# Two products of the states with the weights, moved to the head of their step

## The chip, the cores and the metric

The kernel runs on one core of a Trainium2 chip, as one launch. The metric is the time of an execution on the device in microseconds (us); the median of several executions is given. Engines are called as in the profile: PE (TensorE, matrix products), DVE (VectorE), ACT (ScalarE), POOL (GpSimd), SP (the queue that issues the transfers).

## What is computed

The attention of each of 8 batches and 8 heads works on 512 tokens `x` and 32 states, 64 wide, both ways; the result, 544 rows of 512 per batch, goes through two feed-forward layers.

```python
scores = scale * x @ state.T;   a  = softmax(scores);   xread = a @ state
scores2 = scale * state @ x.T;  a2 = softmax(scores2);  sread = a2 @ x
x = concatenate([xread, sread], tokens)          # (8*544, 8*64)
x = ((x @ w_a) * (x @ w_b)) @ w_out              # d_ff 1536
h = x @ w_in;  out = (h - tanh(h)) @ w_out2      # d_ff 2048
```

## The kernel before

All products are made in three matmuls of a high and a low half each (`split_product`, lines 26 to 28), so that fp32 precision is kept at the speed of the shorter type.

**First layer.** `xread` is never written out. Since it is `a @ state`, the kernel multiplies the states with the weights first: a tile "sw" is the product of the states of one pair of heads (for two batches at once) with 256 columns of `w_a` and of `w_b` (`state_weights`, three matmuls). Then "a" and "b" of a step are products of these tiles with the softmax columns `at` (`hidden`, six matmuls each; lines 510 to 534). A block is one batch (8 blocks of 512 tokens and a ninth of 256 rows, the read states), a step is 128 of the 1536 columns, so a block has 12 steps. In a step `n` ACT copies "a" out of its bank (`copy_a`), DVE multiplies with "b" (`multiply`), ACT rounds the product (`round_ab`), DVE subtracts for the low half (`low_ab`), and the output of step n-1 (`output`, four groups of three matmuls) is accumulated in four banks of their own. At step 1 of each block the accumulators of the block before become y1: ACT casts (`round_y1`, line 721), DVE subtracts (`low_y1`, line 939), SP stores (line 259).

**The states tiles.** A group of two blocks shares 24 tiles, 4 for each two steps. They are made two per step in steps 0 to 9 of an even block, two steps ahead of their use, and the first four of the next group in steps 10 and 11 of the odd block (`step_order`). Each is evicted in two halves: ACT casts (`round_sw`, lines 695 and 699), DVE subtracts (`low_sw`, line 921). An even step's "a" waits for all four tiles of its columns (`sw_low`). The weights of a tile come by two transfers into one of three stages (lines 253, 254) and are split by POOL (lines 370, 372) into one of three homes `wt`; tile v may be split when tile v-3 has been used.

**The ring of banks.** "a", "b", the tiles and the attention work share four PSUM banks in the order of the list `holders`: whoever claims a bank waits until the one four places earlier has been evicted.

**Attention work.** The next block's softmax is spread over the steps as `own`: four transposes of x (steps 0 to 3), scores (4, 5), transposes of a2 (6, 7), sums (8), turned sums (9). DVE's part of step 6 is `shift_tokens` (lines 850, 852), `invert_states` and `copy_a2t` (line 874). Block 0's own softmax stands ahead of all steps.

Each engine has its program written out by hand and works through it in order.

Of the kernel before, what the change touches and what calls it, by code (L numbers as in the profile page):

```python
# [22 lines left out]
def split_product(pe, out, weights, moving, first, last):  # L23

    (w_hi, w_lo), (m_hi, m_lo) = weights, moving
    pe.matmul(out, w_hi, m_hi, start=first, stop=False)  # L26
    pe.matmul(out, w_hi, m_lo, start=False, stop=False)  # L27
    return pe.matmul(out, w_lo, m_hi, start=False, stop=last)  # L28


def build(nc, x, state, w_a, w_b, w_out1, w_in2, w_out2, out):
# [35 lines left out]
    with ExitStack() as outer:  # L67
# [120 lines left out]
        def step_order(blk, f):  # L188

            g = blk // 2  # L190
            made = []
            if blk < B and blk % 2 == 0 and f < F1 - 2:
                made = [("sw", g * TILES + 4 * (f // 2 + 1) + 2 * (f % 2) + u) for u in range(2)]
            if blk < B - 1 and blk % 2 == 1 and f >= F1 - 2:
                made = [("sw", (g + 1) * TILES + 2 * (f - (F1 - 2)) + u) for u in range(2)]
            i = blk + 1
            own = []
            if i < B:
                if f == 0 and i % 2 == 0:
                    own.append(("prep", i // 2))  # L200
                if f < 4:
                    own.append(("xt", PAIRS * i + f))
                elif f < 6:
                    own.append(("st", QUADS * i + f - 4))
                elif f < 8:
                    own.append(("a2t", 2 * i + f - 6))
                elif f == 8:
                    own.append(("sr", i))
                elif f == 9:
                    own.append(("rt", i))  # L210
            return made, own

        holders = [("prep", 0)] + [("xt", p) for p in range(PAIRS)] + [("st", q) for q in range(QUADS)]
        holders += [("sw", t) for t in range(4)] + [("a2t", 0), ("a2t", 1), ("sr", 0), ("rt", 0)]
        for blk in range(B + 1):
            for f in range(F1):
                n = blk * F1 + f
                made, own = step_order(blk, f)
                holders += [("a", n)] + made[0:1] + [("b", n)] + made[1:2] + own
        holders += [("h", m) for m in range((B + 1) * F2)]  # L220
        place = {who: j for j, who in enumerate(holders)}

# [187 lines left out]
        def _(pe):  # L410
# [89 lines left out]
            def state_weights(t):  # L500

                g, pair = t // TILES, t % PAIRS
                ps = claim("sw", t)
                pe.wait_ge(w_ready, stage_no["t", t] + 1)
                pe.wait_ge(bdt_low, 3 * (g + 1))
                quad, half = pair // 2, pair % 2
                parts = [b[:, quad, half, :, :].rearrange("p s m -> p (s m)") for b in (bdth, bdtl)]
                split_product(pe, ps[:, :], parts, tile_home(t), True, True).then_inc(sw_mm, 1)

            def hidden(blk, f, which):  # L510
                n, width = blk * F1 + f, cols(blk)
                ps = claim("ab"[which], n)
                c, at_col = f // 2, which * 2 * P + (f % 2) * P
                if f == 0 and which == 0:
                    pe.wait_ge(at_low, blk + 1)
                if blk < B and blk % 2 == 0 and f % 2 == 0 and which == 0:
                    pe.wait_ge(sw_low, 2 * (blk // 2 * TILES + PAIRS * (c + 1)))
                if blk < B:
                    for quad in range(QUADS):
                        if blk % 2 == 0:  # L520
                            parts = [sw_even[:, c % 2, u, quad, at_col:at_col + P] for u in range(2)]
                        else:
                            parts = [sw_odd[:, c, u, quad, at_col:at_col + P] for u in range(2)]
                        mm = split_product(pe, ps[:, :], parts, [at[blk % 2][:, u, quad * S:(quad + 1) * S] for u in range(2)],
                                           quad == 0, quad == QUADS - 1)
                else:
                    for k in range(KC):
                        t = GROUPS * TILES + c * PAIRS + k
                        if f % 2 == 0 and which == 0:
                            pe.wait_ge(w_ready, stage_no["t", t] + 1)  # L530
                        parts = [w[:, at_col:at_col + P] for w in tile_home(t)]
                        mm = split_product(pe, ps[:, 0:width], parts, [at[0][:, u, k * TAIL:(k + 1) * TAIL] for u in range(2)],
                                           k == 0, k == KC - 1)
                mm.then_inc(b_mm if which else a_mm, 1)

            def output(n, ds):
                blk, f = n // F1, n % F1
                width = cols(blk)
                if ds[0] == 0:
                    pe.wait_ge(ab_low, n + 1)  # L540
                    if blk == 0:
                        pe.wait_ge(w_ready, stage_no["o", f] + 1)
                for d in ds:
                    if f == 0:
                        pe.wait_ge(y1_low, KC * (blk - 1) + d + 1) if blk else None
                    parts = [wo1[:, f, u, d * P:(d + 1) * P] for u in range(2)]
                    split_product(pe, acc[d][:, 0:width], parts, (abh[n % 2][:, 0:width], abl[n % 2][:, 0:width]),
                                  f == 0, f == F1 - 1).then_inc(y1_mm, 1)
# [27 lines left out]
            for blk in range(B + 1):  # L576
                for f in range(F1):
                    n = blk * F1 + f
                    made, own = step_order(blk, f)
                    hidden(blk, f, 0)  # L580
                    for _, t in made[0:1]:
                        state_weights(t)
                    hidden(blk, f, 1)
                    if n > 0:
                        output(n - 1, (0, 1))
                    for _, t in made[1:2]:
                        state_weights(t)
                    if n > 0:
                        output(n - 1, (2,))
                    for kind, v in own:  # L590
                        attend(kind, v)
                    if n > 0:
                        output(n - 1, (3,))
# [41 lines left out]
        def _(act):  # L635
# [65 lines left out]
            def copy_a(n):  # L701
                width = cols(n // F1)
                act.wait_ge(a_mm, n + 1)
                if n > 0:
                    act.wait_ge(ab_low, n)
                act.copy(ab[:, 0:width], bank("a", n)[:, 0:width]).then_inc(a_copied, 1)  # L706
# [46 lines left out]
            for blk in range(B + 1):  # L753
                for f in range(F1):
                    n = blk * F1 + f
                    made, own = step_order(blk, f)
                    copy_a(n)
                    for _, t in made[0:1]:
                        round_sw(t)
                    if f == 1 and blk > 0:  # L760
                        round_y1(blk - 1)
                    round_ab(n)
                    for _, t in made[1:2]:
                        round_sw(t)
                    for kind, v in own:
                        attend(kind, v)
                    if f == 7 and blk + 1 < B:
                        exp_tokens(blk + 1)
                    if f == 10 and blk + 1 < B:
                        round_at(blk + 1)  # L770
                    if f == 10 and blk == B - 1:
                        round_tail()
                    if blk == B and f >= 2 and f % 2 == 1:
                        round_w2(f // 2 - 1)
# [46 lines left out]
        def _(dve):  # L821
# [152 lines left out]
            for blk in range(B + 1):  # L974
                for f in range(F1):
                    n = blk * F1 + f
                    made, own = step_order(blk, f)
                    for _, t in made[0:1]:
                        low_sw(t)
                    if f == 1 and blk > 0:  # L980
                        low_y1(blk - 1)
                    multiply(n)
                    low_ab(n)
                    for _, t in made[1:2]:
                        low_sw(t)
                    for kind, v in own:
                        attend(kind, v)
                    if f == 10 and blk + 1 < B:
                        low_at(blk + 1)
                    if f == 10 and blk == B - 1:  # L990
                        low_tail()
# [61 lines left out]
```

## Time and profile before

| what | value |
|---|---|
| median of 3 runs | 1566.56 us (1566.0 to 1569.78) |
| profiled execution, its time | 1569.24 us |
| profiled execution, its span | 1567.4 us |
| PE busy | 1487.9 us, 95% of the span |
| DVE, ACT, POOL busy | 57%, 40%, 21% |
| mean granted clock of PE | 0.984 |

The span is from the first to the last instruction. Busy time of PE overlaps from one matmul to the next, so it is read with the waits and with the starts. In the profiled execution block 0 begins at 42.5 us and block 2 at 218.9.

### The profile page before, as it was taken

How to read it: one execution, taken by the hardware profiler on the slowest of the kernel's cores; microseconds unless marked ns; L12 is line 12 of the kernel's file. 1: busy time of each engine (PE TensorE's matmuls, PEld its weight loads, DVE VectorE, ACT ScalarE, POOL GpSimd, SP SyncE). 2: the span in 40 equal slices, each digit the busy share in tenths (PEclk: the TensorE clock that was granted, in tenths of full speed). 3: DMA queues.
4: the chain of work that ended last, by engine and by line, in shares of the span. 5: the costliest groups of instructions: out<-in, count | busy, mean ns of one | idle time of the engine just before them, and what ended most of it. 6: DMA issues, size and time to landing. Idle time of an engine off the chain costs nothing.

```text
span 1567.4 us, 18577 instructions
## 1 busy us (share of the span) xinstructions
PE 1487.9 (95%) x6928; PEld 1202.3 (77%) x6928; DVE 891.3 (57%) x1371; ACT 634.0 (40%) x1159; POOL 327.5 (21%) x294
## 2 busy tenths in 40 slices
PE   4899999999999999999978999999999999999998
PEld 2677777777777777778867788888888888888887
DVE  4474456635574466632348765666566665666565
ACT  3443244433553244422234444434344343444443
POOL 3770055203450055230844200000000000000000
PEclk8899999999999999999989999999999999999999
DMA  3532033212322033050434020202002020201000
GB/s 78 138 101 81 11 94 116 60 58 61 121 62 81 1 106 109 27 171 12 158 111 134 14 81 1 81 1 81 1 7 75 1 81 1 81 0 55 0 28 14
DMA packets 88889, 97.67 MB, mean 62 GB/s; under 512 B 40928, under 2 KB 81888, under 8 KB 85728
## 3 DMA queue, kind: packets, MB, share of 16 engines
q1 hardware_dynamic: 88800, 96.49, 19.6%
q8 instruction: 55, 0.90, 0.2%
q14 instruction: 34, 0.28, 0.1%
HBM read 69.73 MB, written 26.74 MB: 62 GB/s over the span
## 4 chain that ended last, share of the span: by engine, by line
PE 73%; DVE 15%; ACT 4%; issue 4%; POOL 2%; DMA 1%; SPq 0%; DVEq 0%; ACTq 0%; POOLq 0%
PE bank L26 24%; PE bank L27 23%; PE bank L28 23%; DVE sw_even L921 3%; DVE sw_odd L921 2%; DVE gs L1012 2%; DVE abl L932 2%; DVE ab L927 1%; ACT abh L713 1%; PE bank L488 1%; DVE gs L1010 1%; DVE gs L1006 1%; ACT sw_even L695 1%; PE bank L455 1%; ACT h L782 1%
## 5 line engine op out<-in xcount | busy, mean ns | idle before, releaser
L798 ACT CAST gh<-gs 128x512 fp32r<-128x512 f32 (+1 forms) x144 | 86.0, 598 | 324.6 <-DVE gs L1012 324.6
L26 PE MATMUL bank<-abh,wo 128*128 128x512 f32 (+1 forms) x432 | 172.8, 400 | 7.4 <-DVE y L939 7.3
L27 PE MATMUL bank<-abl,wo 128*128 128x512 f32 (+1 forms) x432 | 165.6, 383 | 0.0
L28 PE MATMUL bank<-abh,wo 128*128 128x512 f32 (+1 forms) x432 | 165.5, 383 | 0.0
L927 DVE TENSOR_TENSOR ab<-ab,bank 128x512 f32<-128x512 f32 (+1 forms) x108 | 71.0, 658 | 151.4 <-PE bank L28 142.8
L996 DVE TENSOR_TENSOR gl<-gs,gh 128x512 fp32r<-128x512 f32 (+1 forms) x144 | 97.1, 674 | 98.5 <-ACT gh L798 98.3
L1003 DVE TENSOR_SCALAR mask<-gs 128x512 uint8<-128x512 f32 (+1 forms) x144 | 59.5, 413 | 158.7 <-ACT gs L785 158.7
L372 POOL TENSOR_TENSOR wt<-w_stage,wt 128x512 fp32r<-128x512 f32 x108 | 143.2, 1326 | 8.6
L706 ACT COPY ab<-bank 128x512 f32<-128x512 f32 (+1 forms) x108 | 60.7, 562 | 199.5 <-PE bank L28 195.2
L26 PE MATMUL bank<-w2b,gh 128*128 128x512 f32 x340 | 133.2, 392 | 5.4 <-DVE gl L996 5.4
L713 ACT CAST abh<-ab 128x512 fp32r<-128x512 f32 (+1 forms) x108 | 64.5, 597 | 178.4 <-DVE ab L927 178.4
L27 PE MATMUL bank<-xs,w2b 128*128 128x512 f32 (+1 forms) x360 | 135.8, 377 | 0.0
L28 PE MATMUL bank<-xs,w2b 128*128 128x512 f32 (+1 forms) x360 | 135.8, 377 | 0.0
L26 PE MATMUL bank<-xs,w2b 128*128 128x512 f32 (+1 forms) x360 | 135.7, 377 | 0.0
L27 PE MATMUL bank<-w2b,gh 128*128 128x512 f32 x340 | 132.5, 390 | 0.0
L28 PE MATMUL bank<-w2b,gl 128*128 128x512 f32 x340 | 132.3, 389 | 0.0
L370 POOL CAST wt<-w_stage 128x512 fp32r<-128x512 f32 x108 | 81.6, 756 | 234.3 <-PE bank L28 173.3
L932 DVE TENSOR_TENSOR abl<-ab,abh 128x512 fp32r<-128x512 f32 (+1 forms) x108 | 87.7, 812 | 71.6 <-ACT abh L713 71.6
L921 DVE TENSOR_TENSOR sw_even<-bank,sw_even 64x512 fp32r<-64x512 f32 x96 | 66.1, 688 | 96.6 <-ACT sw_even L695 95.1
L782 ACT COPY h<-bank 128x512 f32<-128x512 f32 (+1 forms) x144 | 80.9, 562 | 98.7 <-PE bank L28 98.6
L26 PE MATMUL bank<-at,sw_even 128*128 128x512 f32 (+1 forms) x240 | 93.7, 391 | 26.3 <-DVE sw_even L921 18.3
L1012 DVE TENSOR_TENSOR gs<-gs,h 128x512 f32<-128x512 f32 (+1 forms) x144 | 111.7, 776 | 4.9
(111 smaller groups left out, 3280.0 us busy)
## 6 DMA issues: line engine op xcount, KB each, us to landing
x<-y SPq DMA_DIRECT2D x8, 2048.0 KB, 7.4
xs<-x SPq DMA_DIRECT2D x8, 2048.0 KB, 9.3
w_stage<-in_moe_w_a_dram SPq DMA_DIRECT2D x120, 128.0 KB, 2.1
w_stage<-in_moe_w_b_dram SPq DMA_DIRECT2D x120, 128.0 KB, 2.3
x_sb<-in_x_dram SPq DMA_DIRECT2D x32, 256.0 KB, 4.5
out_dram<-y SPq DMA_DIRECT2D x8, 1024.0 KB, 4.8
v_stage<-in_moe_w_in_dram SPq DMA_DIRECT2D x16, 256.0 KB, 2.9
v_stage<-in_moe_w_out_dram SPq DMA_DIRECT2D x16, 256.0 KB, 3.2
```

What stands on the lines that cost most here:

```text
L26: pe.matmul(out, w_hi, m_hi, start=first, stop=False)
L27: pe.matmul(out, w_hi, m_lo, start=False, stop=False)
L28: return pe.matmul(out, w_lo, m_hi, start=False, stop=last)
L370: pool.tensor_copy(hi, w_stage[:, r, :]).then_inc(w_high, 1)
L372: pool.tensor_tensor(lo, w_stage[:, r, :], plain(hi), ALU.subtract).then_inc(w_ready, 1)
L782: act.copy(h[r][:, 0:width], bank("h", m)[:, 0:width]).then_inc(h_copied, 1)
L798: act.copy(gh[m % 3][:, 0:width], gs[m % 2][:, 0:width]).then_inc(g_high, 1)
L921: dve.tensor_tensor(lo, ps[rows, :], plain(hi), ALU.subtract).then_inc(sw_low, 1)
L927: dve.tensor_tensor(ab[:, 0:width], ab[:, 0:width], bank("b", n)[:, 0:width], ALU.mult).then_inc(ab_done, 1)
L932: dve.tensor_tensor(abl[n % 2][:, 0:width], ab[:, 0:width], plain(abh[n % 2][:, 0:width]), ALU.subtract).then_inc(ab_low, 1)
L996: dve.tensor_tensor(gl[m % 3][:, 0:width], gs[m % 2][:, 0:width], plain(gh[m % 3][:, 0:width]), ALU.subtract).then_inc(g_low, 1)
L1012: dve.tensor_tensor(gs[r][:, 0:width], gs[r][:, 0:width], h[r][:, 0:width], ALU.add).then_inc(g_done, 1)
```

## The change

Both tiles of a step are made at its head, ahead of "a" and "b". On PE the order in a step was a, tile, b, output 0 and 1, tile, output 2, own, output 3; it becomes tile, tile, a, b, output 0 to 2, own, output 3. The list of bank holders follows it, and ACT and DVE evict both tiles ahead of copy_a and of the multiplication. Steps without tiles are as before.

```diff
@@ holders
-                holders += [("a", n)] + made[0:1] + [("b", n)] + made[1:2] + own
+                holders += made + [("a", n), ("b", n)] + own
@@ PE
+                    for _, t in made:
+                        state_weights(t)
                     hidden(blk, f, 0)
-                    for _, t in made[0:1]:
-                        state_weights(t)
                     hidden(blk, f, 1)
                     if n > 0:
-                        output(n - 1, (0, 1))
-                    for _, t in made[1:2]:
-                        state_weights(t)
-                    if n > 0:
-                        output(n - 1, (2,))
+                        output(n - 1, (0, 1, 2))
@@ ACT
+                    for _, t in made:
+                        round_sw(t)
                     copy_a(n)
-                    for _, t in made[0:1]:
-                        round_sw(t)
                     if f == 1 and blk > 0:
                         round_y1(blk - 1)
                     round_ab(n)
-                    for _, t in made[1:2]:
-                        round_sw(t)
@@ DVE
-                    for _, t in made[0:1]:
+                    for _, t in made:
                         low_sw(t)
                     if f == 1 and blk > 0:
                         low_y1(blk - 1)
                     multiply(n)
                     low_ab(n)
-                    for _, t in made[1:2]:
-                        low_sw(t)
```

## Rows read from the trace of the kernel before

**Rows 1.** PE by stretches: length us, PE busy (matmuls), granted clock, DMA share, GB/s.

```profile
109.30:113.00 3.70, 3.66 (x9) 0.54 0.25 75
...
287.00:290.20 3.20, 3.20 (x9) 0.50 0.00 0
...
462.70:467.00 4.30, 4.28 (x19) 1.00 0.05 14
...
637.80:642.00 4.20, 4.20 (x12) 0.59 0.02 6
```

**Rows 2.** PE's waits over the span: total us, times, longest us.

```profile
PE bank L26 <- DVE sw_even L921: 18.3, 20, 2.2
...
PE bank L26 <- DVE y L939: 7.3, 8, 1.5
```

**Rows 3.** Timeline of PE, block 2: start us, length us, instruction, [idle before <- releaser].

```profile
235.30 0.40 PE L28 MATMUL bank<-abh,wo 128*128 128x512 f32 x1
236.61 0.47 PE L26 MATMUL bank<-at,sw_even 128*128 128x512 f32 x1 [0.92 <-DVE sw_even L921]
236.92 0.40 PE L27 MATMUL bank<-at,sw_even 128*128 128x512 f32 x1
...
286.05 0.47 PE L26 MATMUL bank<-at,sw_even 128*128 128x512 f32 x1 [2.23 <-DVE sw_even L921]
...
286.83 0.55 PE L26 MATMUL bank<-at,sw_even 128*128 128x512 f32 x1
...
290.48 0.40 PE L26 MATMUL bank<-at,sw_even 128*128 128x512 f32 x1
```

**Rows 4.** Timelines of ACT and of DVE, block 2, step 4.

```profile
254.39 0.58 ACT L695 CAST sw_even<-bank 64x512 fp32r<-64x512 f32 x1
255.00 0.58 ACT L699 CAST sw_odd<-bank 64x512 fp32r<-64x512 f32 x1
...
255.01 0.68 DVE L921 TENSOR_TENSOR sw_even<-bank,sw_even 64x512 fp32r<-64x512 f32 x1 [3.11 <-ACT sw_even L695]
255.72 0.69 DVE L921 TENSOR_TENSOR sw_odd<-bank,sw_odd 64x512 fp32r<-64x512 f32 x1
```

**Rows 5.** Timelines of DVE and of PE, block 2, step 1.

```profile
230.69 2.48 DVE L939 TENSOR_TENSOR y<-bank,y 128x512 fp32r<-128x512 f32 x4
...
231.53 0.48 PE L26 MATMUL bank<-abh,wo 128*128 128x512 f32 x1 [1.54 <-DVE y L939]
```

**Rows 6.** Timelines of DVE, ACT and PE, block 2, steps 5 to 7.

```profile
268.59 0.69 DVE L840 TENSOR_REDUCE max<-bank 128x1 f32<-128x512 f32 x1
...
270.85 0.58 ACT L706 COPY ab<-bank 128x512 f32<-128x512 f32 x1
...
273.37 0.69 DVE L927 TENSOR_TENSOR ab<-ab,bank 128x512 f32<-128x512 f32 x1
...
277.07 1.22 DVE L850 TENSOR_REDUCE max<-turned 128x32 f32<-128x1024 f32 x1
...
280.28 0.69 DVE L874 COPY work<-bank 128x512 f32<-128x512 f32 x1
...
281.03 0.49 PE L26 MATMUL bank<-wt,bdth 128*128 128x512 f32 x1
```

**Rows 7.** Timelines of POOL and of PE, start of block 0.

```profile
44.99 1.26 POOL L372 TENSOR_TENSOR wt<-w_stage,wt 128x512 fp32r<-128x512 f32 x1
...
46.89 1.27 POOL L372 TENSOR_TENSOR wt<-w_stage,wt 128x512 fp32r<-128x512 f32 x1
...
42.51 0.77 PE L26 MATMUL bank<-at,sw_even 128*128 128x512 f32 x1 [4.50 <-issue]
...
51.88 0.48 PE L26 MATMUL bank<-at,sw_even 128*128 128x512 f32 x1
```

**Rows 8.** Timelines of SP and of POOL, block 2, steps 1 and 2.

```profile
233.20 0.33 SPq L259 DMA_DIRECT2D x<-y  x1
...
241.49 0.61 POOL L370 CAST wt<-w_stage 128x512 fp32r<-128x512 f32 x1 [5.20 <-DMA w_stage<-in_moe_w_b_dram]
```

## Prediction

> **What bounds the kernel now.** I read the table of PE's waits first, since PE carries every product and is idle only for short stretches; then PE's timeline in block 2 (the stretch is typical of the even blocks), the clock by stretches, the timelines of ACT and DVE around steps 4 to 7 of that block, and the timelines of SP, POOL and PE where a tile comes late. In a step PE issues 24 matmuls of the feed-forward part and 6 for the two state tiles, one every 0.23 us when nothing is late (19 in 4.30 us at full clock, [rows 1]). So one tile is 0.69 us, a hidden product (6 matmuls) 1.38, the output (12) 2.8, the attention work 0.6 to 1.9.
>
> Twenty times a hidden product "a" waits for the last subtraction of a states tile, 18.3 us in all; eight times the output waits for the subtractions of y1, 7.3 us [rows 2]. The reader should see in [rows 3] that the wait costs more than its idle figure: 235.30 to 236.61 is 1.31 us start to start, and the next start comes 0.31 later, so 1.31 + 0.31 - 2 x 0.23 = 1.16 are lost where 0.92 are shown as idle. I add 0.24 to each wait. In [rows 3] the wait at 286.05 is 2.23 us, and behind it nine intervals from 286.83 to 290.48 take 3.65 us instead of 2.07. [Rows 1] says why: the granted clock was 0.50 there (1.2 GHz), and it was low again at 637.80 behind the same wait, but 1.00 at 462.70.
>
> **The change part by part.** The number of matmuls, casts, subtractions, splits and DMAs is the same, and neither SP's nor POOL's program is touched: loads and splits keep their order and only come free at other times. On PE the first tile moves up by 1.38 us, the second by 1.38 + 1.38 + 1.38 = 4.1 us within the step. On ACT all four casts now stand ahead of copy_a, on DVE all four subtractions ahead of the multiplication.
>
> *Inside a plain step, nothing is paid.* Count from the head of a step. The tiles end at 0.85 and 1.54 us (starts plus 0.16 of draining, 0.39 of a matmul's length less 0.23), ACT casts every 0.61 us, DVE subtracts 0.62 behind it every 0.71 us [rows 4]. The casts fill 0.9 to 3.3, the subtractions 1.5 to 4.35. Product "a" ends at 2.9, so copy_a is held up by 0.4 us; but the multiplication needs "b", which ends at 4.3, so it loses 0.05. Queued behind it are round_ab and low_ab, done by 6.6; PE needs abl only in the next step at 4.15, that is 7.5 - 6.6 + 4.15 = 5 us later. If DVE had no such cover, each late us would be a us per step.
>
> *The twenty waits go:* the last subtraction ends at 4.35 in its step, and the next "a" now starts 1.38 after the next head, at 8.9. Gain 18.3 + 20 x 0.24 = 23.1 us. It can be less only where another wait is behind it (below). *The half clock behind three of the four step-8 waits goes:* 3.65 - 2.07 = 1.6 each, 4.8 us (block 0 alike: 9 matmuls at 0.54 from 109.30 to 113.00, [rows 1]; bounds 0 and 4 x 1.6 = 6.4).
>
> *The wait for y1 in step 1 shrinks.* copy_a runs 3.3 to 3.9, the first y1 cast ends at about 4.55, its subtraction of 0.7 at 5.3, PE can go at 5.4, against "b" leaving PE at 4.15: 1.26 us lost. Before, 1.54 idle [rows 5] are 1.7 to 1.8 lost. Gain 0.45 in blocks 2, 4, 6: 1.3 us (bounds 0 and 2.5).
>
> *A new wait in step 7.* Four banks go round. The attention's bank of step n used to be taken again by the second tile, 4.8 us into step n+1; now "b" takes it, at 2.77. Only one holder is late enough: the turned a2 of step 6, which DVE copies at the end of a long row. After the max of the second scores ACT is free 270.85 - 268.59 = 2.26 us later [rows 6]. In the new order the scores of step 5 start 6.3 us after its head and end 1.1 later, so ACT is free at 9.65, which is 1.55 into step 6 (step 5 lasts 8.1). Four casts and subtractions then end at 1.55 + 0.62 + 4 x 0.71 = 5.0, where the multiplication starts. From the multiplication to shift_tokens it was 277.07 - 273.37 = 3.70; two subtractions (1.42) leave that stretch: 2.28. From shift_tokens to the end of the copy it was 280.28 + 0.69 - 277.07 = 3.90 [rows 6]. The bank is free at 5.0 + 2.3 + 3.9 = 11.2, "b" wants it at 7.46 + 2.77 = 10.2: 1.0 us in each even block, 4.0 in all (bounds 0, and 2.2 with the half clock, below). Behind the waiting "b" stand the outputs and the rest of PE's queue, all late by as much; copy_a and the casts of that step are done by then and wait for nothing new. Before, the same copy ended at 280.97 and the tile went at 281.03, so the old order just made it.
>
> The Trainium skill ("Perfetto Trace Analysis", Optimization Strategy) says that the same gap repeating on the engine that should be saturated can mean too few buffers in SBUF or PSUM. By that rule the bubble would only move to another claim of the ring; by the rows most of it is a late subtraction and goes, and only the 1.0 us is a bank. By the rule the sum would be 9 (21 less the 12 of the first rival), by the rows 21.
>
> *A new wait in step 3.* POOL splits tile v once tile v-3 is used, about 1.9 us a tile (44.99 to 46.89 in [rows 7]); two in 7.5 us is easy. But the load of the twelfth tile of a group is issued behind the y1 store, and POOL waited 5.20 us for it [rows 8]: store at 233.20, cast at 241.49, ready 1.98 later, 10.3 after the store. The store now goes at 7.1 in step 1, the tile is ready at 17.4; the second tile of step 3 is wanted at 8.7 + 7.46 + 0.69 = 16.9 (step 1 with its y1 wait is 8.7). 0.6 us lost in blocks 2, 4, 6, 1.8 in all (bounds 0 and 3 x 2).
>
> *The start pays.* In block 0 tiles 4 and 5 come late: POOL finishes them at 44.99 + 1.26 = 46.25 and 46.89 + 1.27 = 48.16 [rows 7]. Product "a" used to run at 42.5 while they were split; now it stands behind both. Tile 5's matmuls run 48.25 to 49.6 at the half clock, then "a" and "b" are 12 matmuls: 2.8 us at full, 5.1 at half clock, then 0.36 of transposes. Step 1's "a", which ran at 51.88, would be reached at 52.7 to 55.1; I take 54.3, 2.4 us late (bounds 0.8 and 3.2).
>
> *Sum:* 23.1 + 4.8 + 1.3 - 4.0 - 1.8 - 2.4 = 21.0 us. The profiled execution took 1569.24, so its like takes 1548.2. The median of the three runs is 1566.56, 2.7 lower, so I put the median at 1545.6.
>
> The clock term depends on luck: the same wait of 2.23 brought the half clock in blocks 2 and 6 and not in block 4 [rows 1]. The Trainium skill ("TensorE: Matmul & The Clock Gate", What's actually happening) has the gate look at PE's activity on a time of its own, which no kernel resets. This case's rows agree; by it the term is anything from 0 to 6.4 and the sum 16.2 to 22.6, by the three rows 21.
>
> **The rivals.**
>
> *The wait moves.* The late row on DVE in steps 5 to 7 is still there, and the bank of step 7 could cost as much as step 8 did: 2.2 us and 0.24 and the half clock's 1.6, each block, when DVE reaches the row no earlier than before. For it: the copy is only 1.0 late by my count, and DVE has no free time in that stretch. Against: two subtractions leave its front. Then 4 x 4.0 = 16 instead of 4: 12 less gain, 1557.6; half of that 1551.6.
>
> *No new waits.* If steps 3 and 7 make it (DVE half a us to one us quicker, the load less held up by the store), 5.8 us more are gained: 1539.8. For it: the margins are 1.0 and 0.6 us, within what small shifts do. Against: the DVE row in step 6 has no slack.
>
> *Slower: POOL becomes the bound.* If a tile took POOL over half a step, 3.75 us, each head would wait for it. To come out 0.3% slower (4.7 us; about what a measurement of this kernel can tell from no change) it must eat 21.0 + 4.7 = 25.7 in some 40 steps with tiles, 0.64 a step, so 4.05 us a tile: 1571.3 and more. Against: 1.9 us a tile.
>
> *No change.* If another chain set the length of the even blocks (the next block's softmax columns), the waits would come back under another name: 1566.6. Against: the long waits of PE in these blocks name the states tiles and y1 [rows 2], and none the softmax columns.
>
> **How the numbers follow.** The forecast with its small terms shifting (1541 to 1550) has 0.60. The wait moves, in part or whole (1550 to 1558): 0.17. No new waits (1537 to 1541): 0.16. No change: 0.04. POOL: 0.03. All but the last two are faster by over 0.3% (below 1561.9), so 0.93, 0.04, 0.03. The range 1538 to 1555 leaves out the worse end of the moved wait, the best end of no new waits and the last two, under 0.2.
>
> **What would show it.** Right: no wait of "a" for the states' subtractions; the table of PE's waits names work (the a2 copy) ahead of "b" in step 7 at about 0.8 us idle, POOL's split in step 3 of blocks 2, 4, 6, and y1 at about 1.1 in step 1; clock 1.00 in step 8; step 1 of block 0 begins about 54. Wrong, if step 7's wait is 2 us or falls to the half clock, if POOL's splits hold the heads in other steps, or if block 0 loses more than 3 us at its start.

## The result, and the profile after

The changed kernel takes 1548.9 us (median of four runs, 1545.06 to 1551.84), the kernel before beside it 1567.96: a ratio of 0.9877 with an interval of 0.9851 to 0.9904, or 15 to 23 us less. The prediction was 1545.6 in 1538 to 1555, 21.0 us less.

PE's waits over the span in the profiled execution after (span 1543.3 us; engine, line, releaser: total us, times, longest). The source lines have moved: 933 is `low_y1`, 868 the a2 copy, 915 the tiles' subtraction.

```profile
PE bank L26 <- issue: 10.1, 5, 8.3
...
PE bank L26 <- DVE y L933: 5.6, 8, 1.0
...
PE bank L26 <- DVE work L868: 3.4, 4, 1.7
```

The row of 18.3 us with its 20 waits [rows 2] has no successor: no "a" of a step waits for a tile's subtraction any more. The y1 row went from 7.3 to 5.6, and a row that was not there before names the a2 copy. In the row "issue" the profile names no releaser: it was 5.5 us in two waits before, and it now holds two at the start (8.33 and 0.29) and the three of step 3 for POOL's split.

Timeline of PE after, the start of block 0, step 7 of block 0, and steps 1, 3 and 7 of block 2:

```profile
45.98 0.77 PE L26 MATMUL bank<-wt,bdth 128*128 128x512 f32 x1 [8.33 <-issue]
...
103.62 0.50 PE L26 MATMUL bank<-at,sw_even 128*128 128x512 f32 x1 [1.69 <-DVE work L868]
...
227.03 0.48 PE L26 MATMUL bank<-abh,wo 128*128 128x512 f32 x1 [0.98 <-DVE y L933]
...
239.04 0.47 PE L26 MATMUL bank<-wt,bdth 128*128 128x512 f32 x1 [0.46 <-issue]
...
272.94 0.50 PE L26 MATMUL bank<-at,sw_even 128*128 128x512 f32 x1 [0.57 <-DVE work L868]
```

What is to be seen: the first tile of block 0 starts at 45.98, when POOL has split it, with "a" behind it; 0.98 answers to the 1.54 of [rows 5]; the tile at 239.04 is the second of step 3, held by POOL's split; the wait at 272.94 stands ahead of "b". They are the same in blocks 4 and 6 (0.98, 0.50 and 0.49, 0.57).

PE by stretches after: the slow start, and step 8 of blocks 0 and 2, which answer to [rows 1] (length, busy and matmuls, granted clock, DMA share, GB/s):

```profile
45.98:51.00 5.02, 4.73 (x11) 0.53 0.39 108
51.00:53.00 2.00, 2.00 (x12) 1.00 0.55 158
...
109.00:113.00 4.00, 4.00 (x19) 1.00 0.15 40
280.00:284.00 4.00, 4.00 (x20) 1.00 0.22 66
```

In the eight blocks of 512 tokens the half clock is left at the start alone; behind the wait of 9.57 us ahead of the second layer it comes as before.

Where the 24.1 us between the two profiled spans come from, by the starts of the turned sums (step 9, PE, line 497) on both timelines; each line is the stretch from the one above it:

| stretch | before | after | difference |
|---|---|---|---|
| span's start to block 0's own turned sums | 37.35 | 36.99 | -0.4 |
| to the turned sums in block 0 | 88.97 | 86.63 | -2.3 |
| to the turned sums in block 1 | 76.65 | 75.83 | -0.8 |
| to the turned sums in block 2 | 100.05 | 93.46 | -6.6 |
| to the turned sums in block 3 | 76.63 | 75.82 | -0.8 |
| to the turned sums in block 4 | 98.46 | 93.49 | -5.0 |
| to the turned sums in block 5 | 76.63 | 75.83 | -0.8 |
| to the turned sums in block 6 | 100.03 | 93.49 | -6.5 |
| the rest | 912.63 | 911.76 | -0.9 |

All of it lies in the even blocks and their edges. Block 4 gained 1.6 less than blocks 2 and 6: it is the block in which the clock had not fallen before [rows 1].

### The profile page after: what moved, and what is told of

Its sections match the earlier page's. It is cut to its first block, busy times and chain, and to the rows that moved or that the text cites. A ratio compares the mean times of both kernels' runs of the same rounds, so it can differ in the third digit from the quotient of the medians.

```text
span 1543.3 us, 18577 instructions
## 1 busy us (share of the span) xinstructions
PE 1476.0 (96%) x6928; PEld 1199.5 (78%) x6928; DVE 889.5 (58%) x1371; ACT 633.9 (41%) x1159; POOL 314.0 (20%) x294
## 4 chain that ended last, share of the span: by engine, by line
PE 82%; DVE 9%; issue 3%; ACT 2%; POOL 2%; DMA 1%; SPq 0%; DVEq 0%; ACTq 0%; POOLq 0%
PE bank L26 27%; PE bank L27 26%; PE bank L28 26%; DVE gs L1004 2%; PE bank L488 1%; DVE gs L1002 1%; PE bank L455 1%; DVE gs L998 1%; PE bank L465 1%; ACT h L776 1%; ACT gs L779 1%; DVE mask L995 1%; POOL wt L372 1%; DVE sw_odd L915 1%; POOL sw_even L372 1%
## 5 line engine op out<-in xcount | busy, mean ns | idle before, releaser
L372 POOL TENSOR_TENSOR wt<-w_stage,wt 128x512 fp32r<-128x512 f32 x108 | 140.0, 1296 | 8.6
L926 DVE TENSOR_TENSOR abl<-ab,abh 128x512 fp32r<-128x512 f32 (+1 forms) x108 | 82.6, 765 | 71.5 <-ACT abh L709 71.5
L370 POOL CAST wt<-w_stage 128x512 fp32r<-128x512 f32 x108 | 72.1, 667 | 222.8 <-PE bank L28 146.5
L1002 DVE COPY_PREDICATED gs<-mask,tanh 128x512 f32<-128x512 uint8 (+1 forms) x144 | 104.7, 727 | 15.1 <-DVE gs L998 0.5
L26 PEld LDWEIGHTS bank<-abh,wo 128*128 128x128 f32 x432 | 81.5, 189 | 35.8 <-issue 21.1
```

The lines of the kernel that those rows point to most:

```text
L370: pool.tensor_copy(hi, w_stage[:, r, :]).then_inc(w_high, 1)
L372: pool.tensor_tensor(lo, w_stage[:, r, :], plain(hi), ALU.subtract).then_inc(w_ready, 1)
L926: dve.tensor_tensor(abl[n % 2][:, 0:width], ab[:, 0:width], plain(abh[n % 2][:, 0:width]), ALU.subtract).then_inc(ab_low, 1)
L1002: dve.copy_predicated(gs[r][:, 0:width], mask[r][:, 0:width], tanh[r][:, 0:width]).then_inc(merged, 1)
```

## The experiments

Where nothing else is said, an edit is to the changed kernel. Ratios are to the kernel before, on the same chip.

**Even steps alone.** Tiles at the head in even steps, old order in odd steps:

```diff
-                holders += made + [("a", n), ("b", n)] + own
+                if f % 2 == 0:
+                    holders += made + [("a", n), ("b", n)] + own
+                else:
+                    holders += [("a", n)] + made[0:1] + [("b", n)] + made[1:2] + own
...
```

with the same condition on PE, ACT and DVE.

> Tiles at the head in even steps only (0, 2, 4, 6, 8 and step 10 of the odd blocks); odd steps in the old order. Theory (what mattered is the distance from the last subtraction of an odd step's second tile to the next even step's product a): an even step's a now stands 1.4 us later in its step, and in step 7 the bank of the turned a2 goes to the second tile again, 4.8 us in, so the 18.3 us of waits of a and the half clock are gone, no wait ahead of b in step 7, none for POOL's split in step 3, the y1 wait of 1.54 stays, the start pays its 1.5 us: about 26 us less than the kernel before, a ratio of 0.983. Rival (each half of the moved work gives half of the gain): 10 us less, 0.994.

Measured: 1545.45 us, 0.9861 (0.9846 to 0.9876), as much as the whole change. Half of the moved work gives all of the gain, so the rival falls. 22 us were gained where 26 were expected; the timeline of PE shows what was left out:

```profile
226.71 0.48 PE L26 MATMUL bank<-abh,wo 128*128 128x512 f32 x1 [1.54 <-DVE y L955]
...
293.54 0.47 PE L26 MATMUL bank<-at,sw_even 128*128 128x512 f32 x1 [0.60 <-DVE sw_even L937]
```

Step 10 of an even block has no tiles, so nothing put its "a" later: the wait of 0.6 for step 9's tile stays in the four even blocks (with one of 0.20 in step 8 of block 0, 2.6 us in five waits). No wait for the a2 copy and none in step 3, as expected.

**Odd steps alone.** The same with `f % 2 == 1`.

> Tiles at the head in odd steps only; even steps in the old order. Theory: the odd step's second tile is evicted early, so the 18.3 us of waits of a go; but in step 6 DVE reaches its long row 1 us later than in the change, and b of step 7 stands 2.8 us in, so its wait for the a2 copy grows to about 2.0 us in each even block (0.57 and once 1.69 in the change), POOL's split in step 3 still holds 0.5, the start pays nothing: 18 us less than the kernel before, a ratio of 0.988, and 0.991 if the half clock follows the 2 us waits. Rival (each half gives half): 10 us less, 0.994, with no larger wait in step 7.

Measured: 1558.38 us, 0.9942 (0.9927 to 0.9957). The figure is the rival's, the trace is not. PE's waits, a stretch at the start, and two behind the a2 wait (blocks 2 and 6):

```profile
PE bank L26 <- DVE work L890: 10.4, 4, 2.8
```

```profile
55.10:58.00 2.90, 2.90 (x7) 0.51 0.41 106
...
278.80:282.50 3.70, 3.70 (x11) 0.64 0.24 71
...
625.50:629.00 3.50, 3.49 (x15) 1.00 0.25 75
```

The waits for tiles are gone as in the whole change, and 10.4 us of a2 waits eat the gain: 2.54 in blocks 2, 4 and 6, 2.81 in block 0, and the half clock behind two of the four (0.64 in block 2, 0.70 in block 4; 1.00 in blocks 6 and 0). The theory had the place and the direction, 2.0 us as the size. Two tiles at the start also waited for POOL (0.84 and 1.42) where nothing was expected, and the clock was at half behind them too (0.51). In step 3 the wait was 0.46, 1.18 and 0.47.

**The a2 copy first.** On DVE, in step 6:

```diff
-                        shift_tokens(v // 2)
-                        invert_states(v // 2)
                         copy_a2t(v // 2)
+                        shift_tokens(v // 2)
+                        invert_states(v // 2)
```

> The change, with DVE's copy of the turned a2 ahead of shift_tokens and invert_states in step 6. Theory (b of step 7 waits for that copy alone): the copy is done 3.2 us sooner, the waits of 0.57 in blocks 2, 4, 6 and 1.69 in block 0 are gone and nothing takes their place: 4.4 us less than the change, a ratio of 0.985 to the kernel before. Rival (DVE's row in steps 5 to 7 is the bound and the bank only its first sign): PE waits elsewhere in steps 7 or 8 for as long, and the time is that of the change, 0.988.

Measured: 1543.73 us, 0.9849 (0.9833 to 0.9865). No wait for the a2 copy is left. In its place stands one of 0.50 ahead of the sums of block 0, and none at that place in blocks 2, 4 and 6. So the wait of step 7 was the bank, and the rest of DVE's row is covered.

**Tiles between a and b.**

```diff
-                holders += made + [("a", n), ("b", n)] + own
+                holders += [("a", n)] + made + [("b", n)] + own
...
```

PE, ACT and DVE follow, with `copy_a` ahead of the casts.

> Both tiles between a and b instead of ahead of a. Theory: evicted by 5.7 us of the step instead of 4.4, still ahead of the next a, so all waits of a for the tiles are gone too; the start pays nothing (1.5 us less than the change), POOL's split in step 3 holds nobody (2 less), but the y1 wait of step 1 grows by 1.1 in blocks 2, 4, 6 (3.3 more) and the step-7 wait by 0.7 in each even block (2.8 more): 2.5 us more than the change, a ratio of 0.9895. Rival (it is the place at the head that counts): the waits of a come back in part, 0.993 or more.

Measured: 1555.89 us, 0.9922 (0.9906 to 0.9937). Timeline of PE, and a stretch of block 2:

```profile
104.56 0.50 PE L26 MATMUL bank<-at,sw_even 128*128 128x512 f32 x1 [3.04 <-DVE work L868]
...
230.98 0.48 PE L26 MATMUL bank<-abh,wo 128*128 128x512 f32 x1 [2.29 <-DVE y L933]
...
278.64 0.50 PE L26 MATMUL bank<-at,sw_even 128*128 128x512 f32 x1 [1.24 <-DVE work L868]
```

```profile
231.00:234.50 3.50, 3.50 (x11) 0.62 0.35 150
```

No "a" waits for a tile, which the rival needs. The waits that were to grow did: y1 to 2.29, a2 to 1.24, as worked out; block 0's a2 wait to 3.04, 0.6 more than that. What was not foreseen is that the longest, and one of the three y1 waits of 2.29, now brought the half clock (0.65 in block 0, 0.62 here). Against the change's first profile the y1 waits cost 3.9 us more, the a2 waits 3.3 and these two falls of the clock about 3.2, while the start gives back 1.2 and step 3 its 2.2: 7.0 in all, and the two ratios are 7 us apart. So the head is the better place through these two waits and the clock behind them.

**The change again, and y1 first.** The second of these moves ACT's casts and DVE's subtractions of y1 to the head of step 1:

```diff
+                    if f == 1 and blk > 0:
+                        round_y1(blk - 1)
                     for _, t in made:
                         round_sw(t)
                     copy_a(n)
-                    if f == 1 and blk > 0:
-                        round_y1(blk - 1)
...
```

> The change as it is, beside the next three on the same chip: 0.988 of the kernel before, with the same waits on PE as in its first profile (y1 0.98 and 0.58, the a2 copy 0.57, POOL's split 0.5); whether the a2 wait of block 0 is 1.69 again.

> The change, with ACT's four casts and DVE's four subtractions of y1 ahead of those of the tiles and of copy_a in step 1. Theory (the wait ahead of the output of step 1 is ACT's and DVE's order, not the output of the step before): the eight y1 waits go (5.6 us idle, with 0.24 each 7.5), and because the store of y1 now goes 4 us sooner POOL's twelfth split is no longer late in step 3 (2.2 more); the tiles end 1.4 us later in step 1, which nobody waits for: 9.7 us less than the change, 0.982 of the kernel before. Rival (the casts wait for the last output of the step before anyway, or the tiles that stand behind y1 are late for the next a): as much wait under another name, 0.988.

Measured: the change 1548.03 us, 0.9875 (0.9859 to 0.9892), its waits as in the first profile but for the tile of step 3 in block 2, 1.61 instead of 0.46 (1.50 and 1.52 in the runs with the a2 copy first and with the split after the copy). There POOL's load landed later: its cast came 9.44 us after the store, 8.27 in the first profile; why stays open. In block 8 the clock fell as well, behind two waits for POOL's splits; the first profile has the same two waits, and there it stayed at 1.00. Timeline of PE in the repeat, and the stretch behind the second wait, in the repeat and then in the first profile:

```profile
734.78 0.39 PE L26 MATMUL bank<-at,sw_even 128*128 128x256 f32 x1 [0.48 <-POOL sw_even L372]
...
736.68 0.39 PE L26 MATMUL bank<-at,sw_even 128*128 128x256 f32 x1 [1.28 <-POOL sw_even L372]
```

```profile
737.00:740.60 3.60, 3.60 (x20) 0.53 0.41 118
...
734.80:738.40 3.60, 3.60 (x30) 1.00 0.42 122
```

Y1 first: 1535.09 us, 0.979 (0.9775 to 0.9805), 12.9 less than the change where 9.7 were expected. No y1 wait and no wait in step 3 is left. The stretch to the turned sums of block 2 takes 91.51 us instead of 93.46 in the first profile, block 3 from its first transposes to its turned sums 58.05 instead of 58.86, as expected. The surplus is at the end: the stretch behind block 6's turned sums takes 907.65 instead of 911.76, of which 1.4 are the y1 waits of blocks 7 and 8. In block 8 POOL's load stands behind a y1 store too, and PE's waits for POOL's splits there fell from 3.2 us in three waits to one:

```profile
PE bank L26 <- POOL sw_even L372: 1.5, 1, 1.5
```

**The store later.** On SP the store of y1 goes behind the loads of step 2:

```diff
-                    if blk > 0 and f == 1:
+                    if blk > 0 and f == 2:
                         store_y1(blk - 1)
```

> The change, with SP's store of y1 behind the loads of step 2 instead of ahead of them. Theory (POOL's twelfth split is late because its load stands behind the store in SP's queue): no wait of about 0.5 in step 3 of blocks 2, 4 and 6, POOL's wait for that load well under 10.38 us; 2.2 us less than the change, which the time of one execution can't show, so the trace decides. Rival (the load is late from the traffic, not from its place): the wait stays.

Measured (one run): 1545.46 us. The waits of step 3 are gone in all three blocks; in block 8, where the loads still stand behind the store, the waits for POOL stay (0.48, 1.27, 1.47). But those for the a2 copy grew to 1.69 in blocks 4 and 6, and stayed at 0.57 in block 2, with no edit near them:

```profile
272.57 0.50 PE L26 MATMUL bank<-at,sw_even 128*128 128x512 f32 x1 [0.57 <-DVE work L868]
...
442.24 0.50 PE L26 MATMUL bank<-at,sw_even 128*128 128x512 f32 x1 [1.69 <-DVE work L868]
```

The same kernel's DVE and POOL, step 6 of block 2, then of block 4:

```profile
270.01 1.22 DVE L846 TENSOR_TENSOR turned<-turned,max 128x1024 f32<-128x1024 f32 x1
271.15 0.58 DVE L862 TENSOR_SCALAR eps<-sum 128x2 f32<-128x2 f32 x1
...
270.01 1.70 POOL L370 CAST wt<-w_stage 128x512 fp32r<-128x512 f32 x1 [3.46 <-PE bank L28]
...
438.55 1.68 DVE L846 TENSOR_TENSOR turned<-turned,max 128x1024 f32<-128x1024 f32 x1
440.16 1.23 DVE L862 TENSOR_SCALAR eps<-sum 128x2 f32<-128x2 f32 x1
...
438.55 0.61 POOL L370 CAST wt<-w_stage 128x512 fp32r<-128x512 f32 x1 [3.46 <-PE bank L28]
439.24 2.12 POOL L372 TENSOR_TENSOR wt<-w_stage,wt 128x512 fp32r<-128x512 f32 x1
```

The two instructions have the same start in the trace. In block 2 POOL's cast of 0.61 is drawn out to 1.70 and DVE's subtraction runs freely; in block 4 POOL's cast runs freely and DVE's row is 1.1 longer, with 1.23 us for an instruction on 128x2 elements. That is the difference between 0.57 and 1.69.

**The split after the copy.** To try that, POOL's split of the tile that falls into step 6's row is held until DVE has copied:

```diff
                     hi, lo = tile_home(v)
+                    if v < GROUPS * TILES and v % TILES == TILES - 3:
+                        pool.wait_ge(a2t_dve, 2 * (v // TILES) + 2)
```

> The change, with POOL's split of the 22nd tile of a group held until DVE has copied the turned a2 of step 6, so that POOL does not run beside DVE's long row. Theory (the a2 wait is 1.69 where POOL's subtraction holds up DVE's row, and 0.57 where DVE comes first): the row from shift_tokens to the end of the copy is about 3.7 us in all four even blocks, the wait ahead of b is 0.57 or less in all four, block 0 too. Rival (block 0's row is long for another reason, its later start or its slower scores): 1.69 again in block 0, with POOL idle beside it.

Measured (one run, 1545.71 us): block 0's a2 wait is 0.34, those of blocks 4 and 6 0.15, block 2's is too short to be listed. DVE's row and POOL in block 0:

```profile
100.80 1.23 DVE L848 TENSOR_TENSOR turned<-turned,max 128x1024 f32<-128x1024 f32 x1
101.94 0.17 DVE L864 TENSOR_SCALAR eps<-sum 128x2 f32<-128x2 f32 x1
102.14 0.17 DVE L866 RECIPROCAL inv<-eps 128x2 f32<-128x2 f32 x1
102.23 0.67 DVE L870 COPY work<-bank 128x512 f32<-128x512 f32 x1
...
102.96 0.62 POOL L372 CAST wt<-w_stage 128x512 fp32r<-128x512 f32 x1 [3.87 <-DVE work L870]
```

Without POOL beside it the small instruction takes 0.17 us, and even the 0.58 of block 2 was contention. The rival is out.

**Three together.** The a2 copy first, y1 first, and the old order in the first two steps of block 0:

```diff
-                holders += made + [("a", n), ("b", n)] + own
+                if n > 1:
+                    holders += made + [("a", n), ("b", n)] + own
+                else:
+                    holders += [("a", n)] + made[0:1] + [("b", n)] + made[1:2] + own
...
```

> The change with the a2 copy first, y1 first, and the old order in the first two steps of block 0. Theory: waits of y1 (7.5), of the a2 copy (4.4), of POOL's split (2.2) and about 1 us at the start are gone: 15 us less than the change, 0.978 of the kernel before. Rival (engines off the path are at their limit and the gains don't add): 0.982, that of the y1 edit alone.

Measured: 1528.33 us, 0.975 (0.9735 to 0.9764), the fastest kernel of the study, 19.7 less than the change on the same chip, where 15 were expected and y1 first alone had given 3.2 more than expected. The gains add. In blocks 1 to 7 PE has no wait left that its timeline lists. The start's part is small: to the turned sums of block 0 it took 84.62 us, against 85.82 with the a2 copy first alone, and a wait of 0.52 for a tile that POOL had not split stands at step 2.

## Why the prediction held

**The twenty waits** (23.1 us forecast). All twenty went, and the even-steps and odd-steps runs show that their cause was the distance between an odd step's second tile and the next "a", from whichever side it is widened.

**The half clock** (4.8). Right: block 2 gained 1.6 and block 6 1.5 more than block 4, and step 8 runs at 1.00.

**y1** (1.3 gained). 1.54 became 0.98 in three blocks, 1.7 us. Near in size; the y1-first run shows that the whole wait was the order on ACT and DVE.

**Step 7** (4.0 lost). Three waits of 0.57 and one of 1.69, with 0.24 for each 4.4 us. The bank and the releaser were as forecast, and the copy-first run took the wait away. That the sum came so near to 4.0 is in part luck: no block lost 1.0, three lost 0.8 and block 0 lost 1.9, near the 2 us that was to show the forecast wrong. DVE after, block 0 and block 2 (multiplication in block 2, start of the row, copy):

```profile
98.86 1.21 DVE L844 TENSOR_REDUCE max<-turned 128x32 f32<-128x1024 f32 x1
...
102.90 0.67 DVE L868 COPY work<-bank 128x512 f32<-128x512 f32 x1
...
267.15 0.69 DVE L921 TENSOR_TENSOR ab<-ab,bank 128x512 f32<-128x512 f32 x1
...
269.13 1.21 DVE L844 TENSOR_REDUCE max<-turned 128x32 f32<-128x1024 f32 x1
...
272.21 0.67 DVE L868 COPY work<-bank 128x512 f32<-128x512 f32 x1
```

I took the row's 3.90 us as fixed. It was 3.75 in block 2, where POOL's cast gave way, and 4.71 in block 0 (98.86 to 103.57), where DVE's row did; from the multiplication to the row it was 1.98 in block 2 instead of 2.28.

**Step 3** (1.8 lost). 0.46, 0.50 and 0.49, 2.2 us. The store-to-tile time of 10.3 held in this profile (store at 228.70, split done at 238.94; 1.2 longer in block 2 of the repeat):

```profile
228.70 0.33 SPq L259 DMA_DIRECT2D x<-y  x1
...
237.66 1.28 POOL L372 TENSOR_TENSOR wt<-w_stage,wt 128x512 fp32r<-128x512 f32 x1
```

That the same store delays POOL in block 8 was overlooked; it is not a cost of the change, but a gain that lay open.

**The start** (2.4 lost). From the turned sums to the first transposes of step 0 it took 14.17 us before and 15.71 after: 1.5, inside the bounds: "a" and "b" took 3.4 us (49.31 to 52.70), between the forecast's 2.8 and 5.1. In steps 1 and 2 the new order makes 1.1 good, but by waits of the old order (0.27 and 0.38) that are already among the twenty.

The measured terms come to 23.1 + 4.8 + 1.7 - 4.4 - 2.2 - 1.5 = 21.5, the median moved by 19.1 and the two profiled spans by 24.1. 0.4 of the 24.1 lies ahead of block 0, some 1 us in step 6 of blocks 2, 4 and 6, where "a" had waited for 0.09, too short for the list; the rest, about 1 us, I can't assign. The two profiled executions took 1569.24 and 1545.06 us, further apart than the medians, so the spans show more than the ratio. How far executions of the changed kernel differ is seen in the repeat, whose span is 3.6 us longer: 0.7 up to step 7 of block 0, 1.1 in step 3 of block 2, and 1.5 for the half clock in block 8.

**The rivals.** "The wait moves" was the nearest: its mechanism is real, and in the odd-steps run it is what happens, 2.5 to 2.8 us in step 7 and the half clock twice. In the change itself DVE reached its row earlier, as forecast. By the rule on repeating gaps of the Trainium skill ("Perfetto Trace Analysis", Optimization Strategy) the sum would have been 9. The median moved by 19. The gap that did come back, in step 7, was a bank, as by that rule, but the copy-first run took it away without one bank more. "No new waits" fell by the rows of steps 3 and 7. POOL did not become the bound, and no other chain took over the even blocks.

## What to carry to other kernels

When a product waits for an eviction, count the distance between the two in the order that is written out, and ask who takes each buffer next: moving two producers forward also moved the claim of a bank from 4.8 to 2.8 us into a step, and that was the largest cost. Small waits of PE are worth their refill too (0.24 us here), and single ones of 1.97 to 3.04 us brought the half clock in 7 of 12 cases of these runs, about 1.6 us each time. After such a change read the new list of waits and move the next late producer: three such edits gave as much again as the change.

## What the runs showed of the hardware

DVE and POOL shut each other out here. In the same step of the same kernel either POOL's cast took 1.70 us instead of 0.61 or DVE's row 1.1 us more; the starts in the trace are the same, so what decides between the two is not shown. Held apart, an operation on two columns fell from 1.23 or 0.58 to 0.17 us. The Trainium skill ("SBUF — State Buffer", SBUF: two separate sides) describes a pair of SBUF ports that DVE and GpSimd take exclusively for a whole instruction; the rows agree: in block 4 DVE's operation on two columns ends when POOL's subtraction does (441.39 and 441.36).

Whether waits of PE bring the half clock is not a matter of one wait's length alone. Of the single waits, those of 1.69 never did (six of them); 1.97 did, 2.23 in two of three blocks, 2.29 in one of three, 2.54 in two of three, 2.81 did not, 3.04 did. Shorter ones did it in pairs: 0.48 and 1.28 in block 8, in four of the nine profiled executions that have them, and 0.84 and 1.42 at the start of the odd-steps run.
